# VectorE reads the outputs of attention ahead of the softmax work of a slot

**Profiler page.** One profiled execution on the slowest core, in us unless ns is written; L12 is line 12 of the kernel. 1 busy time (PEld: TensorE's weight loads), 2 busy tenths in 40 slices (PEclk: granted clock), 3 DMA queues, 4 the chain that ended last, 5 costly groups with the idle time before them and its releaser, 6 DMA issues.

```text
span 2043.5 us, 35803 instructions
## 1 busy us (share of the span) xinstructions
PE 2023.1 (99%) x11751; PEld 1857.2 (91%) x11751; DVE 1286.9 (63%) x2724; ACT 788.9 (39%) x1577; POOL 1306.5 (64%) x1905
## 2 busy tenths in 40 slices
PE   8999999999999999999999999999999999999999
PEld 5899999999988999899899899989988998998998
DVE  6776877755486556556565655655566565565565
ACT  5565655544333333233243323323342332333332
POOL 4454555465476666767776666676867667676663
PEclk8999999999999999999999999999999999999999
DMA  5444444422212222222232222222222222222221
GB/s 135 121 121 108 128 112 106 103 70 78 58 62 73 63 71 72 62 72 64 71 97 69 72 62 72 68 66 72 62 73 93 73 71 63 72 62 72 64 70 62
DMA packets 178082, 161.46 MB, mean 79 GB/s; under 512 B 28992, under 2 KB 127808, under 8 KB 177984
## 3 DMA queue, kind: packets, MB, share of 16 engines
q1 hardware_dynamic: 177696, 159.93, 27.9%
q10 hardware_dynamic: 288, 0.30, 0.0%
HBM read 155.47 MB, written 4.72 MB: 78 GB/s over the span
## 4 chain that ended last, share of the span: by engine, by line
PE 95%; DVE 3%; ACT 1%; POOL 1%; issue 0%; DMA 0%; DVEq 0%; ACTq 0%; SPq 0%
PE bank L907 38%; PE bank L853 34%; PE bank L788 9%; PE bank L795 9%; PE bank L779 2%; PE bank L754 1%; PE bank L764 1%; PE bank L750 1%; POOL xw L619 0%; POOL wl L603 0%; DVE xl L1275 0%; PE bank L724 0%; ACT wh L972 0%; DVE prob L1254 0%; DVE relu L1293 0%
## 5 line engine op out<-in xcount | busy, mean ns | idle before, releaser
L678 POOL TENSOR_TENSOR el<-ew,eh 128x256 fp32r<-128x256 f32 x672 | 472.2, 738 | 295.1 <-ACT eh L972 295.1
L1425 DVE SCALAR_TENSOR_TENSOR z_sb<-bank,gate,z_sb 128x512 f32<-128x512 f32 x540 | 404.1, 749 | 251.8 <-PE bank L907 251.8
L853 PE MATMUL bank<-xh,eh 128*128 128x384 f32 x1344 | 450.4, 335 | 0.0
L853 PE MATMUL bank<-xh,el 128*128 128x384 f32 x1344 | 450.2, 335 | 0.0
L907 PE MATMUL bank<-fh,gl 128*128 128x512 f32 x1152 | 450.2, 391 | 0.0
L907 PE MATMUL bank<-fl,gh 128*128 128x512 f32 x1152 | 450.0, 391 | 0.0
L853 PE MATMUL bank<-xl,eh 128*128 128x384 f32 x1344 | 449.6, 335 | 0.0
L907 PE MATMUL bank<-fh,gh 128*128 128x512 f32 x1152 | 449.1, 390 | 0.4 <-DVE z_sb L1416 0.4
L688 POOL TENSOR_TENSOR fl<-fw,fh 128x256 fp32r<-128x256 f32 x384 | 276.8, 752 | 138.1 <-ACT fh L972 137.7
L972 ACT ACTIVATE p<-bank 128x384 f32<-128x384 f32 x96 | 47.2, 492 | 669.3 <-PE bank L853 669.3
L603 POOL TENSOR_TENSOR wl<-stage,wh 128x256 fp32r<-128x256 f32 x256 | 199.0, 798 | 131.0 <-ACT wh L972 130.3
(11 more groups left out here) (122 smaller groups left out, 2930.6 us busy)
## 6 DMA issues: line engine op xcount, KB each, us to landing
fw<-in_moe_w_dram SPq DMA_DIRECT2D x96, 512.0 KB, 3.7
ew<-in_moe_w_dram SPq DMA_DIRECT2D x96, 256.0 KB, 2.8
stage<-in_moe_w_in_dram SPq DMA_DIRECT2D x64, 256.0 KB, 2.9
stage<-in_moe_w_out_dram SPq DMA_DIRECT2D x64, 256.0 KB, 2.6
a<-in_moe_w_dram SPq DMA_DIRECT2D x96, 128.0 KB, 2.7
ew<-in_moe_w_dram SPq DMA_DIRECT2D x96, 128.0 KB, 2.8
acc<-in_k_dram SPq DMA_DIRECT2D x24, 288.0 KB, 4.4
acc<-in_q_dram SPq DMA_DIRECT2D x24, 288.0 KB, 4.7
```

The lines of the kernel that those rows point to most:

```text
L678: last = pool.tensor_tensor(el[r][:, a, :, :], ew[r][:, a, :, :], f(eh[r][:, a, :, :]), ALU.subtract)
L853: done = pe.matmul(ps, w[r][:, a, kc, :], x[:, b, kc, :], start=(first and kc == 0 and w is eh and x is xh), stop=(kc == 1 and w is el), s ...
L1425: dve.scalar_tensor_tensor(out=z, in0=ps, scalar=weight, in1=z, op0=ALU.mult, op1=ALU.add).then_inc(z_free, 1)
```

**Starting point.**

| | before |
|---|---|
| time, median of 3 runs | 2044.92 us (2043.31 to 2045.22) |
| the profiled execution | 2045.22 us, span 2043.5 us |
| PE busy | 2023.1 us (99%) |
| DVE busy | 1286.9 us (63%) |
| ACT busy | 788.9 us (39%) |
| POOL busy | 1306.5 us (64%) |
| 0 to 60 us | PE busy 47.35, DVE 38.99, ACT 33.44, POOL 28.05; granted clock 0.85 |
| 60 to 130 us | PE busy 69.19 of 70, DVE 56.24; granted clock 0.99 |

**Task.**

```python
# attention: q, k, v are (4, 8, 576, 64), window 128
scores = scale * np.matmul(q, k.transpose(0, 1, 3, 2))
scores = np.where((rel >= 0) & (rel < 128), scores + bias, -1e9)
attn = np.exp(scores - scores.max(-1, keepdims=True))
attn = attn / (attn.sum(-1, keepdims=True) + 1e-9)
x = tokens_by_features(np.matmul(attn, v))        # (2304, 512)
# MLP: w_in (512, 2048), w_out (2048, 512)
r = np.maximum(x @ w_in, 0.0)
x = (r * r) @ w_out
# experts: w_gate (512, 8), w1 (8, 512, 1024), w2 (8, 1024, 512)
P = balanced(np.exp(x @ w_gate - (x @ w_gate).max()))   # 8 rounds
for e in range(8):
    out += P[:, e:e + 1] * (np.maximum(x @ w1[e], 0.0) @ w2[e])
```

**Patch.**

`stretch` calls `softmax` for each slot and then `o_lo` for the outputs that are ready. With the change `softmax` calls `o_lo` itself, behind `fold` and in front of the sums. The last slot of a batch, and slots in which `softmax` isn't called, keep the old place.

```diff
@@ -1237,6 +1237,9 @@
                 sums, inv = (z[0:nq, (j - 1) % 2, :] for z in (psums, rinv))
                 if mine:
                     fold(b, j, n)
+                for blocks in read_out(b, j):
+                    if j < SLOTS - 1:
+                        o_lo(b, blocks, read_out(b, j)[-1][-1])
                 if before:
                     dve.wait_ge(exp_done, b * STEPS + j)
                     dve.tensor_scalar(sums, sums, EPS, None, ALU.add).then_inc(dve_chain, 1)
@@ -1284,7 +1287,8 @@
                         if j - 1 < STEPS:
                             softmax(b, j, bufs(b))
                         for blocks in read_out(b, j):
-                            o_lo(b, blocks, read_out(b, j)[-1][-1])
+                            if j - 1 >= STEPS or j == SLOTS - 1:
+                                o_lo(b, blocks, read_out(b, j)[-1][-1])
                     if what == "l1":
                         i, c = a
                         g = w * NB1 + i
```

**Effect.** The edit hardly moved the run time (-0.18%).

| | before | after |
|---|---|---|
| median of 14 runs each | 2043.64 us (2041.40 to 2046.90) | 2039.43 us (2037.94 to 2043.08) |
| the profiled execution | 2045.22 us, span 2043.5 | 2037.94 us, span 2036.2 |
| first dense matmul of the MLP starts | 57.3 us | 49.9 us |
| granted clock, 40 to 50 us | 0.57 | 1.00 |
| granted clock, 50 to 58 us | 0.71 | 0.79 |

The ratio is 0.9982, with a 95% interval of 0.9974 to 0.9990: 3.7 us less, between 2.0 and 5.3. The two profiled executions are 7.3 us apart, because one of before lies above its median and the one of after is the fastest of its 14. So a difference between the two traces must not be read as the gain before its price is taken from timed runs.

A forecast was written before the change was run, and what follows sets the result against it. Bound: the first batch's chain through TensorE's waits for the low copy; later, saturated TensorE. Seven waits at 0.65 to 0.75 us give 4.5 to 5 us less, forecast 2040.4 us, range 2036.5 to 2044.4 us.

The forecast's parts named there:

- the chain's term: First batch: attention products end 0.65 to 0.75 us earlier per wait, times seven waits, 4.5 to 5 us.
- the lower end of the range: First batch: less idle time could keep TensorE at its higher clock longer; counted only towards 2036.5 us.
- the sentence on the later batches: Three later batches: slots lie between dense matmuls, TensorE's only shown wait is 0.7 us, so nothing expected.
- the normalization comes later: Slot shown: normalization ends about 0.35 us later, near 36.6, and the transposition behind the products needs it.
- The second block's mask: Slot shown: the pair's second block still waits for GpSimd's mask, ending at 36.20, so not all of 1.35 us survives.
- The way to the other side: VectorE's wait for the high copy delays each exponential 0.4 us or more, ten slots, about 2047 us; chance 0.09.
- its slot: First-batch slot shown: high copy done (34.06 plus 0.32) before predicated copy ends at 34.78; subtraction could end near 35.2, not 36.53.

**Why the prediction was right.**

The time came where it was forecast: 2040.4 us was said, 4.5 us less than before, and 2039.43 us was measured, 4.2 us less by the medians and 3.7 us by the ratio (0.18%, just inside the bound of 0.2%). So the outcome was the one that the forecast gave 0.39 (within 0.2%), not the likelier one of 0.52. And the near hit is luck in part: the time is the sum of a gain in the first batch that came out larger than forecast, by the medians, and a loss in the later batches that the forecast had put at nothing.

**The main cause of the gain** is the wait of the attention products of the first batch (batch 0) for the PSUM bank of the outputs. ScalarE copies the high part of the outputs out of this bank, VectorE then subtracts it to get the low part (the low copy), and before that the next products may not overwrite the bank. The low copy stood behind a whole slot of softmax work. The forecast took seven such waits, 9.3 us in all, as the place where the change acts; 1.2 us in three waits were left. With the move in batch 0 alone the kernel took 2037.44 us against 2043.77. With the old order but a second PSUM bank, so that nobody waits for the low copy, it took 2035.41 us, and adding the move to the second bank brought no gain (2036.64 us on another chip; the ratios to the kernel before are 0.9958 and 0.9961). So it was the bank, and not the order on VectorE as such.

**The size in batch 0.** The forecast gave the chain 0.65 to 0.75 us per wait, 4.5 to 5 us in all; 6.3 us were measured, with an interval of 4.1 to 9.0 us, so the chain's term isn't shown to be wrong. It kept the clock out of its sum and put it only into the lower end of the range. Two measurements say that the clock is a part of the 6.3 us. With matmuls put into the waits, and the products still waiting for 6.2 us, the kernel took 2041.55 us, 2.2 us less than before (interval 0.2 to 3.9). And at one and the same mean clock of an execution, 0.997, the kernel before took 2042.5 us (mean of 8 executions), the move in batch 0 alone 2038.0 us (one) and the change without its costly slot in the later batches 2038.1 us (two): about 4.5 us, which is what the chain was forecast to give. With three executions on one side this is an indication, not a proof. In the profiled execution before, the granted clock was 0.57 from 40 to 50 us; between two levels, 0.5 and 1, this means some 86% of the stretch at 1.2 GHz (an estimate from the mean). After the change it was 1.00 in the profiled execution, but 0.83 and 0.82 in the traces of the two other kernels named here, which have the same order in batch 0.

**The step that failed**, though the time came out right, is the sentence on the later batches, "there I expect nothing from the change". It was argued from TensorE's waits before, which were almost nil. But no wait means only that VectorE was in time there, not that it had time to spare: the low part of the dense layer's squares was ready 0.13 us ahead of the matmul that needs it. With the move in batches 1 to 3 alone the kernel took 2046.36 us, 2.6 us more than before. In slot 15 of each of these batches VectorE now waits 0.82 us for two high copies of ScalarE instead of doing softmax work meanwhile. The dense layer's square then starts 0.32 us later and takes 0.54 us longer, because it now runs beside a subtraction of GpSimd, and TensorE's matmul comes 0.77 us later, three times (2.3 us). With only that slot put back the kernel took 2036.54 us and had no such stall.

**What held.** The forecast said that the normalization comes later and takes up part of the gain. In the trace after the change ten transpositions start late by 5.1 us in all, where the one before has no such row. In the slot shown the transposition starts 0.10 us behind the end of the normalization; for the other nine the profile doesn't name what released them. The second block's mask was also named as a limit. It shows up as four waits of 1.5 us in all, but with these brought down to 0.3 us, by GpSimd's work in another order, the kernel with the move in batch 0 alone took 2037.41 us instead of 2037.44, so it was no limit of the whole.

**The way to the other side** was to be VectorE's wait for the high copy in front of the minimum passes, with a late exponential. The forecast took its slot, in which the high copy was ready, as typical, and counted ten slots. The move acts in eight slots of batch 0, and in seven of them VectorE waits for the high copy, 4.5 us in all; exponentials waited 6.1 us where they had waited 2.3. With the low copy one step earlier still, in front of the predicated copy, the wait for the high copy (all of batch 0, 4.9 us with the move in batch 0 alone) grew to 8.2 us and that of the exponentials to 8.4 us, and the kernel took 2039.64 us in place of 2037.44. In the change's place the delay was smaller than the gain. With the low copy behind both minimum passes the products waited 6.7 us and the exponentials 2.5, and the time was the same (2037.08 us): in batch 0 the move shifts waits between two chains. The total wait of one engine for one tile is therefore no measure of the gain.

**What to carry to other kernels.**

Where a product waits for a buffer that another engine reads late, a second buffer is at least as good as an earlier read: 2035.4 us with two banks against 2037.4 us with the move in the same batch. On the same chip each of the five executions with two banks (at most 2036.0 us) was faster than each of the six with the move (at least 2036.3 us), though the intervals against the kernel before overlap. Before a read is moved forward on a busy engine, look in each slot at whether its own input is there yet; where it isn't, the engine waits in front of work that it could have done, and a saturated engine behind it that never waited can begin to. Ask this of the slots that differ (here the one with no predicated copy in front and two pieces to read), not of a typical one. Two reads of the trace answer it: when the input is ready, and how long before its consumer the delayed work ends.

**What the runs showed of the hardware.**

In batch 0, where TensorE waits up to 1.9 us at a time, the mean granted clock of a stretch often lies below full speed, between the two levels (1.2 and 2.4 GHz) that it is a mean of, and it differs between executions with the same order of work: 0.57 and 0.55 from 40 to 50 us in two traces with batch 0 in the old order, whose first dense matmuls start 2.3 us apart, and 1.00, 0.83 and 0.82 in three traces with the new order. The rows of the kernel after and of the one moved only in batch 0:

```profile
40.00:50.00 10.00, 5.86 (x49) 3.28 (x47) 8.61 (x39) 7.64 (x29) 7.10 (x15) 1.00 0.33 75
```

```profile
40.00:50.00 10.00, 6.67 (x48) 3.58 (x46) 8.09 (x39) 7.37 (x29) 6.96 (x14) 0.83 0.32 74
```

The first has TensorE busy for the smaller part and the clock at full speed, so the busy time of a stretch doesn't tell its clock. Thirteen matmuls whose results nobody uses, in front of the dense layer, went with a start 0.7 us later and a time 2.1 us shorter (2035.34 against 2037.44 us, with overlapping intervals), and with the clock at 1.00 instead of 0.78 from 50 to 58 us. The page "TensorE: Matmul & The Clock Gate" of the Trainium skill, section "What's actually happening", says that the throttled state is the default and that activity releases it; the traces agree, in that the added matmuls went with the higher clock.

VectorE's multiplication of two SBUF operands (128x288) took 0.46 us with GpSimd idle (at 135.26 us of the trace after and 144.07 us of the one before) and 0.98 us while GpSimd's subtraction ran beside it. Of the 0.85 us by which slot 15 delays the dense layer, this doubling makes 0.54 us and the wait for the high copies the rest. The page "GPSIMD Engine Reference" of the Trainium skill, section "Specifications", says that GpSimd shares its SBUF interfaces with VectorE and contends with VectorE's instructions that have two SBUF inputs; the trace agrees, with 0.98 us beside 0.46.
